# Attention and two MLPs: exponential with row sum on ScalarE from PSUM, and a reordered opening

## What was changed

For all 48 groups the subtraction on VectorE is replaced by a small multiply of the row maximum by minus the scale; ScalarE reads the scores from PSUM and takes the exponential with that bias, once for each of the 4 pairs, with the row sum accumulated in the same instruction. VectorE's row sum goes. A score bank is now free for the next group when the exponentials have read it. In the opening the loads are reordered (queries and keys ahead of the first weights), one filler product goes from each of six groups, and the splitting of the first weights into high and low parts stands later: chunk 0 goes to another place, the others one group later and the last chunk into `up(0)`.

```diff
--- before.py
+++ after.py
@@ -167,7 +167,7 @@
         probs_T = sb("probs_T", [KEYS, PAIRS, P], AT + 24576)
         ident = sb("ident", [P, P], AT + 26624)
         row_max = sb("row_max", [P, 2, PAIRS], AT + 27136)
-        row_sum = sb("row_sum", [P, PAIRS], AT + 27168)
+        row_sum = sb("row_sum", [P, 2, PAIRS], AT + 27168)
         row_inv = sb("row_inv", [P, 2, PAIRS], AT + 27200)
 
         LE = R0 + 45696
@@ -192,9 +192,8 @@
         v_loaded = [sem(f"v_loaded{i}") for i in range(3 + ALONE)]
         scored = sem("scored")
         max_ready = sem("max_ready")
-        centred = sem("centred")
+        bias_ready = sem("bias_ready")
         exped = sem("exped")
-        sum_ready = sem("sum_ready")
         sum_eps = sem("sum_eps")
         inv_ready = sem("inv_ready")
         probs_ready = sem("probs_ready")
@@ -451,6 +450,7 @@
                     if m == 0 and s == 0:
                         store_plain(9)
                         store_plain(10)
+                        load_v(GPS + 2)
                     if m == 0 and s - 2 in PLAIN_AT:
                         store_plain(PLAIN_AT[s - 2])
                     if m == 1:
@@ -495,33 +495,31 @@
 
             load_qk(0)
             load_qk(1)
-            load_qk(2)
-            load_v(0)
-            for n in range(3, 9):
+            for n in range(2, 7):
                 load_qk(n)
                 load_v(n - 2)
-                if n in (4, 6):
-                    load_raw(sp, -1, n // 2 - 2)
-            load_v(7)
-            load_v(8)
+            load_raw(sp, -1, 0)
+            load_qk(7)
+            load_v(5)
+            load_raw(sp, -1, 1)
+            for n in range(8, 11):
+                load_qk(n)
+                load_v(n - 2)
+            load_raw(sp, -1, 2)
+            load_qk(11)
             for n in range(9, GPS):
-                load_qk(n)
                 load_v(n)
-            load_raw(sp, -1, 2)
+            store_plain(0)
+            load_qk(GPS)
             load_raw(sp, -1, 3)
-            load_qk(GPS)
-            store_plain(0)
-            load_qk(GPS + 1)
-            load_raw(sp, -1, 4)
             for n in range(8, GPS):
                 store_plain(2 * n - 15)
                 store_plain(2 * n - 14)
-                if n == 8:
-                    load_qk(GPS + 2)
-                else:
-                    load_v(GPS + n - 9)
-                if n < GPS - 1:
-                    load_raw(sp, -1, n - 3)
+                if n < 10:
+                    load_qk(GPS + n - 7)
+                else:
+                    load_v(GPS + n - 10)
+                load_raw(sp, -1, n - 4)
             up(0)
             down(0)
             up(1)
@@ -553,7 +551,7 @@
             def scores(n):
                 pe.wait_ge(qk_loaded[group_slot(n)], 16 * group_round(n))
                 if n >= 2:
-                    pe.wait_ge(centred, n - 1 if n < GPS else n)
+                    pe.wait_ge(exped, PAIRS * (n - 1 if n <= GPS else n))
                 src = qk_of(n)
                 for h in range(H):
                     p, hh = divmod(h, 2)
@@ -733,7 +731,7 @@
                 if unit_a is not None:
                     plain(unit_a)
                 else:
-                    warm(4)
+                    warm(3)
                 if n + 3 < GPS:
                     scores(n + 3)
                 mix(n)
@@ -749,8 +747,11 @@
         @block.scalar
         def _(act):
             def exponentiate(n):
-                act.wait_ge(centred, n + 1)
-                nc.scalar.activation(probs_of(n), probs_of(n), ACT.Exp, scale=SCALE).then_inc(exped, 1)
+                act.wait_ge(bias_ready, n + 1)
+                for p in range(PAIRS):
+                    nc.scalar.activation(probs_of(n)[:, p, :], ps[:, score_bank(n), p * KEYS:(p + 1) * KEYS], ACT.Exp,
+                                         bias=row_max[:, n % 2, p:p + 1], scale=SCALE,
+                                         accum_out=row_sum[:, n % 2, p:p + 1]).then_inc(exped, 1)
 
             def turned(n):
                 act.wait_ge(probs_turned, n + 1)
@@ -897,6 +898,8 @@
                             bend_plain(PLAIN_AT[s - 1])
                         if s in (0, 2):
                             high_plain(2 + s // 2)
+                        if s == 3:
+                            high_F(7)
                     if split_at(m, s, 0):
                         b, i = split_at(m, s, 0)
                         if b < NB:
@@ -966,7 +969,7 @@
                         if n - ND == 5:
                             load_raw(act, 2, 2)
 
-            FIRST_HIGH = {3: 0, 4: 1, 6: 2, 7: 3, 8: 4, 9: 5, 10: 6, 11: 7}
+            FIRST_HIGH = {6: 1, 7: 2, 8: 3, 9: 4, 10: 5, 11: 6}
             act.wait_ge(half_set, 1)
             nc.scalar.activation(first_act[:], half[:], ACT.Exp)
             exponentiate(0)
@@ -980,6 +983,8 @@
                     bend_plain(unit_b)
                 if n + 2 < GPS:
                     exponentiate(n + 2)
+                if n == 5:
+                    high_F(0)
                 evict_x(n)
                 if n == 5:
                     high_plain(0)
@@ -999,22 +1004,19 @@
                 s = ps[:, score_bank(n), 0:PAIRS * KEYS].rearrange("p (a b) -> p a b", a=PAIRS)
                 dve.wait_ge(scored, n + 1)
                 if n >= 2:
-                    dve.wait_ge(centred, n - 1)
+                    dve.wait_ge(exped, PAIRS * (n - 1))
                 nc.vector.reduce_max(row_max[:, n % 2], s, AX_X).then_inc(max_ready, 1)
                 dve.wait_ge(max_ready, n + 1)
-                nc.vector.tensor_tensor(probs_of(n), s, row_max[:, n % 2].unsqueeze(2).to_broadcast(per_key),
-                                        ALU.subtract).then_inc(centred, 1)
+                nc.vector.tensor_scalar_mul(row_max[:, n % 2], row_max[:, n % 2], -SCALE).then_inc(bias_ready, 1)
 
             def normalise(n):
                 s = probs_of(n)
-                dve.wait_ge(exped, n + 1)
-                nc.vector.reduce_sum(row_sum[:], s, AX_X).then_inc(sum_ready, 1)
-                dve.wait_ge(sum_ready, n + 1)
-                nc.vector.tensor_scalar_add(row_sum[:], row_sum[:], EPS).then_inc(sum_eps, 1)
+                dve.wait_ge(exped, PAIRS * (n + 1))
+                nc.vector.tensor_scalar_add(row_sum[:, n % 2], row_sum[:, n % 2], EPS).then_inc(sum_eps, 1)
                 dve.wait_ge(sum_eps, n + 1)
                 if n >= 2:
                     dve.wait_ge(probs_ready, n - 1)
-                nc.vector.reciprocal(row_inv[:, n % 2], row_sum[:]).then_inc(inv_ready, 1)
+                nc.vector.reciprocal(row_inv[:, n % 2], row_sum[:, n % 2]).then_inc(inv_ready, 1)
                 dve.wait_ge(inv_ready, n + 1)
                 nc.vector.tensor_tensor(s, s, row_inv[:, n % 2].unsqueeze(2).to_broadcast(per_key),
                                         ALU.mult).then_inc(probs_ready, 1)
@@ -1140,6 +1142,8 @@
                         if s == 0:
                             gate_plain(9)
                             gate_plain(10)
+                            low_F(6)
+                        if s == 4:
                             low_F(7)
                         if s - 2 in PLAIN_AT:
                             gate_plain(PLAIN_AT[s - 2])
@@ -1234,7 +1238,7 @@
                             low_2(2, 0)
                             low_2(2, 1)
 
-            FIRST_LOW = {4: 0, 5: 1, 7: 2, 8: 3, 9: 4, 10: 5, 11: 6}
+            FIRST_LOW = {5: 0, 7: 1, 8: 2, 9: 3, 10: 4, 11: 5}
             nc.vector.memset(w_lo[:, CH - 1, 0:3, :].bitcast(F32), 0.0).then_inc(warm_zeroed, 1)
             nc.vector.memset(half[:], 0.5).then_inc(half_set, 1)
             centre(0)
```

## The computation

```python
for c in range(S // 32):                       # left context 16, right context 8
    k_full = concat([mem_k, k[:, :, l_start:r_end]], axis=2)     # 8 memory keys
    scores = scale * q_c @ k_full.T
    a = np.exp(scores - scores.max(-1))
    a = a / (a.sum(-1) + 1e-9)
    out[:, :, c_start:c_end] = a @ v_full
x = out.transpose(0, 2, 1, 3).reshape(B * S, H * D)
h = x @ w_in                                   # first MLP
x = (h * np.clip(h + 3.0, 0.0, 6.0) / 6.0) @ w_out
h = x @ w_in2                                  # second MLP
out = np.maximum(0.01 * h, h) @ w_out2
```

## Where the time went without the edit

| | before |
|---|---|
| median of three runs | 1069.9 us (1068.42 to 1070.18) |
| the profiled execution | 1068.3 us, span 1066.5 us |
| TensorE matmuls busy | 1052.9 us, 99% of the span |
| VectorE busy | 841.0 us, 79% |
| ScalarE busy | 526.6 us, 49% |
| first `plain` product starts | 34.2 us |
| last `plain` product starts | 138.9 us |
| granted TensorE clock | 0.999 of full speed |

### One profiled run, no edit

How to read it: one execution, slowest core, us unless ns; L and a number is a source line. 1 busy time by engine, 2 the same in 40 slices (tenths; PEclk the granted TensorE clock), 3 DMA queues, 4 the chain that set the end, 5 groups by cost and what they waited for, 6 DMA issues and landing times.

```text
span 1066.5 us, 18846 instructions
## 1 busy us (share of the span) xinstructions
PE 1052.9 (99%) x7196; PEld 1025.6 (96%) x7196; DVE 841.0 (79%) x1269; ACT 526.6 (49%) x863; POOL 116.4 (11%) x134
## 2 busy tenths in 40 slices
PE   8999999999999999999999999999999999999998
PEld 6889999999999999999999999999999999999998
DVE  6767899797698996959687999485798987768593
ACT  3545566565577754444444555242455544444441
POOL 0011312000024410000000450000134100000000
PEclk9999999999999999999999999999999999999999
DMA  8766656445258636251612554334367362525201
GB/s 219 210 195 196 210 162 185 152 148 169 98 184 275 202 129 223 93 204 40 203 69 74 190 188 147 121 124 165 136 228 269 119 207 90 192 89 202 95 31 45
DMA packets 91785, 167.41 MB, mean 157 GB/s; under 512 B 8656, under 2 KB 74192, under 8 KB 91184
## 3 DMA queue, kind: packets, MB, share of 16 engines
q1 hardware_dynamic: 87088, 149.42, 42.4%
q10 hardware_dynamic: 4608, 16.78, 4.9%
HBM read 103.25 MB, written 62.91 MB: 156 GB/s over the span
## 4 chain that ended last, share of the span: by engine, by line
PE 92%; DMA 3%; DVE 2%; issue 1%; SPq 0%; ACT 0%; DVEq 0%
PE ps L718 44%; PE ps L651 37%; PE ps L606 6%; PE ps L560 2%; PE ps L583 2%; PE ps L572 2%; DMA first_qk<-in_qk_t 2%; DMA w_raw<-in_w_up 1%; DMA g_dram<-g 1%; DVE s L1110 0%; DVE o L1072 0%; DVE g L1117 0%; DVE w_lo L1024 0%; SPq L401 0%; DVE row_max L1003 0%
## 5 line engine op out<-in xcount | busy, mean ns | idle before, releaser
L718 PE MATMUL ps<-o,w_hi 128*128 128x384 f32 x1792 | 454.5, 334 | 0.4 <-issue 0.4
L651 PE MATMUL ps<-o,w_hi 128*128 128x384 f32 x1568 | 401.7, 337 | 0.7 <-DVE s L1110 0.7
L718 PEld LDWEIGHTS ps<-o,w_hi 128*128 128x128 f32 x1792 | 323.2, 188 | 0.9 <-issue 0.7
L718 PE MATMUL ps<-o,w_lo 128*128 128x384 f32 x896 | 299.3, 334 | 0.0
L839 ACT CAST o<-G 128x768 fp32r<-128x768 f32 x224 | 186.4, 838 | 213.0 <-PE ps L718 193.6
L651 PEld LDWEIGHTS ps<-o,w_hi 128*128 128x128 f32 x1568 | 280.9, 188 | 5.4 <-issue 2.0
L1078 DVE TENSOR_TENSOR o<-G,o 128x768 fp32r<-128x768 f32 x224 | 214.6, 968 | 90.4 <-ACT o L839 90.4
L651 PE MATMUL ps<-o,w_lo 128*128 128x384 f32 x784 | 262.3, 335 | 0.0
L718 PEld LDWEIGHTS ps<-o,w_lo 128*128 128x128 f32 x896 | 168.2, 188 | 0.0
L651 PEld LDWEIGHTS ps<-o,w_lo 128*128 128x128 f32 x784 | 147.2, 188 | 0.0
L1110 DVE TENSOR_TENSOR s<-s,ps 128x384 f32<-128x384 f32 x168 | 90.5, 550 | 56.9 <-PE ps L651 56.6
(11 more groups left out here) (70 smaller groups left out, 1026.4 us busy)
## 6 DMA issues: line engine op xcount, KB each, us to landing
g_dram<-g SPq DMA_DIRECT2D x256, 192.0 KB, 2.0
G<-g_dram SPq DMA_DIRECT2D x128, 384.0 KB, 4.7
qk<-in_qk_t SPq DMA_DIRECT2D x42, 330.0 KB
w_raw<-in_w_up ACTq DMA_DIRECT2D x16, 512.0 KB, 4.2
w_raw<-in_w_down ACTq DMA_DIRECT2D x16, 512.0 KB, 5.0
v_win<-in_v_w SPq DMA_DIRECT2D x42, 192.0 KB, 4.1
x<-d SPq DMA_DIRECT2D x16, 384.0 KB, 2.7
x<-x SPq DMA_DIRECT2D x4, 1536.0 KB, 7.1
```

Source lines behind the costliest of these rows:

```text
L651: last = nc.tensor.matmul(ps[:, u_bank(J, op), 0:TH], wt, ot, start=(n == 0 and op in (1, 2, 5)), stop=(n == 5), skip_group_check=True)
L718: last = nc.tensor.matmul(ps[:, banks.start + e, 0:TH], wt, ot, start=(fresh and c == 0 and i == 0), stop=(c == CH - 1 and i == 2), skip_g ...
```

## Measured

New time over old: 1.0116, so slower.

| | before | after |
|---|---|---|
| median of four executions | 1069.3 us (1068.42 to 1070.18) | 1083.6 us (1078.74 to 1086.6) |
| ratio | | 1.0116, 95% interval 1.0093 to 1.0139 |
| the profiled execution | 1068.3 us | 1081.1 us |
| span | 1066.5 us | 1079.1 us |

A forecast was written before the change was run, and what follows sets the result against it. The prediction took TensorE, busy 99% of the span, as the bound. Savings of 2.0, 1.0 and 2 us, together 5.0, less 1.7 us given back, left net 3.3 us: 1066.6 us, between 1062.5 and 1071.5.

The forecast's parts named there:

- the term for what is given back: Scores waiting until all four exponentials have read the bank, plus ScalarE's 0.6 us more a group between evictions: 1.7 us lost.
- The rival for slower: Long stretch: ScalarE's 0.6 us shows on TensorE in a third of 36 groups, 7.2 us; 1072.1 us; chance of slower 0.20.
- The size of the exponentials: ScalarE's softmax: four exponentials a group at 0.28 us each, 1.1 us a group, replacing one of 523 ns; sum's cost excluded.
- The gain on VectorE: VectorE's softmax work: subtraction and row sum go, a tiny multiply comes; load falls by about 0.9 us a group.
- the 2 us that were forecast: Opening: about half of the transposes' 3.8 us wait for normalised rows goes with the lighter VectorE, 2 us.
- the two terms: Opening: six filler products fewer save 2.0 us; earlier query and key loads save 1.0 us of TensorE's 1.3 us wait.

## Afterwards

### Why the prediction was wrong

The forecast was 3.3 us less, 1066.6 us between 1062.5 and 1071.5; measured were 14.3 us more by the medians (1083.6 us), 1.16% by the recorded ratio (0.93% to 1.39%).

**The main cause is the score bank, held until four exponentials on ScalarE have read it.** In the kernel before, VectorE's subtraction copied the scores out of PSUM and freed the bank. In the change ScalarE frees it. TensorE's scores waited 11.2 us for exponentials, in 9 places of up to 2.4 us; before there was no such wait. In five of the places, 1.00 us each, ScalarE's program had an eviction ahead of the exponentials that waits for the unit TensorE was computing: TensorE waited for ScalarE, which had just been waiting for TensorE. In the longest, 2.4 us, the exponentials began as soon as they could, but VectorE had come late with the row maximum, behind weights whose splitting the change had moved; with the new opening and the old softmax the scores waited 1.4 us at this place. With VectorE's copy put back, and the exponentials and their sums left on ScalarE, the waits for exponentials were gone and 0.88 of the 1.16% with them (1073.0 us). With the order turned round, exponentials ahead of the evictions, and the same load on ScalarE, the waits fell to 5.0 us and the time to 1077.9 us. How the cost of the held bank divides between the place in the order and the length of the exponentials is not shown, as no run had shorter ones from PSUM.

**The step that failed is the term for what is given back.** The prediction named the mechanism, scores that wait until all four exponentials have read the bank, and more work on ScalarE, and put 1.7 us on both, worked out from no row; the one size beside it was a length, 0.6 us more a group. With the new softmax alone and the opening as before, the scores waited 9.1 us and the kernel took 0.86% more. What counted was when ScalarE reached the exponentials and was done with them. Near 117 us the bias lay ready for 1.92 us before ScalarE, which stood at an eviction, took up the first of them, and nothing in the length of an exponential tells that.

**The rival for slower had the right sign and nearly the size of the softmax's part, but not the path.** It let ScalarE's added 0.6 us a group show through in a third of the 36 groups of the long stretch, 7.2 us, and took the opening's 5.0 us off that: 1072.1 us, which lay outside the range given. The softmax alone waited 9.1 us. Where the bank is free, no cost of the added work shows: with the bank freed by VectorE, ScalarE still had 29.5 us more of it than before, and the kernel was as fast as with the new opening alone (ratios 1.0028 and 1.0026), though the row sum that VectorE saves there is in that number too. Where the bank is held the length does count: with exponentials 0.87 us shorter, most of a wait of 1.00 us would be gone (an estimate from the lengths below).

**The size of the exponentials was too small.** 0.28 us each and 1.1 us a group were estimated, without the cost of the sum. Measured were 0.34 us, another 0.20 us to read the sum, partly overlapped, and 1.39 us from the first start to the last end of a group. That is 0.87 us a group more than before, 42 us in 48 groups, about the 41 us that ScalarE gained; to the loss it adds that the bank is held longer. The Trainium skill, page "ScalarE: Activation LUTs", section "What ACT_TABLE_LOAD costs", gives 280 ns plus 0.833 ns a column for an activation with a bias from memory and 93 ns less without that operand; an estimate by these figures is 360 ns and 266 ns for 96 columns. The traces agree roughly, with 338 ns from PSUM with the bias and 273 ns from SBUF without.

**The gain on VectorE came, and was outweighed.** VectorE's work fell by 0.86 us a group, where 0.9 was forecast. The waits of the transposes for normalised rows fell from 3.8 to 0.3 us, more than the 2 us that were forecast. The scores' waits stood in their place.

**The opening did not pay 3.0 us.** Fewer filler products, which only keep TensorE running, and the earlier loads of queries and keys were to bring 2.0 and 1.0 us. With the opening alone TensorE's busy time fell by 2.7 us, but its idle time grew by 1.5: the waits for queries and keys went from 1.3 to 2.5 us, and the scores waited 1.7 us for VectorE in the place of 0.3, behind the moved splitting of weights. At the full clock it took 1067.4 us against 1068.3, a gain within the scatter. With the fillers put back the wait for queries and keys was 0.5 us: in that execution the earlier loads did nearly what was forecast, and without the fillers TensorE waited where it had computed them. As far as single executions show, the two terms bought the same time in part and should not have been added.

**The clock took more.** TensorE, idle more between 20 and 32 us, was often granted half its clock behind that. With the opening alone the median became 0.26% slower (0.04% to 0.47%), 1071.0 us and more in each execution whose mean clock was below 0.997. With the fillers put back the opening alone was at 1.0005 (0.9990 to 1.0021), but in the whole change they brought nothing (1083.2 us). What exactly puts the clock at risk there is open. The two halves, 0.86% for the softmax and 0.26% for the opening, add up to the 1.16% of both within their intervals.

### What to carry to other kernels

Moving an operation to an idle engine moves the release of its input buffer too. Before the lengths are summed, look at what stands ahead of it in that engine's program: if that waits for the producer of the buffer, the producer will wait for itself. A short copy by an engine that comes by in time can be worth more than the work it costs: here 0.56 us a group on VectorE, and 10.6 us of the kernel. Where there is no such engine, try the releasing instruction ahead of the evictions in the order, which took 5.7 us off here. And work that fills a wait and the shortening of that same wait are one saving, not two.

### What the runs showed of the hardware

An activation that accumulates a row sum appears as two instructions on ScalarE, ACTIVATE and ACTIVATION_READ_ACCUMULATOR; the second took 203 ns (190 ns in the kernel that reads SBUF). Four pairs of them over 96 columns started every 0.32 us and took 1.39 us, where one exponential over all 384 columns took 0.52 us.

The granted clock fell to 0.50, 1.2 of 2.4 GHz, after TensorE had been busy 5.83 of 10 us between 20 and 30 us, and in another kernel after 2.07 of 4 us. But in the opening alone TensorE was busy less, 1.67 of 4 us between 26 and 30 us, with no fall behind it, and one and the same kernel (the opening alone) had a mean clock of 1.000 in one execution and 0.994 in another, 1067.4 and 1076.3 us. Between 50 and 1060 us it fell only in kernels whose scores wait for exponentials: once in the change and once with the exponentials first, three times in the change with its fillers back, each time right behind such a wait of 1.4 to 2.4 us, but never with the softmax alone, which has waits of up to 2.0 us. These are single profiled executions, so they show that such a wait can be followed by a fall, not how often. The Trainium skill, page "TensorE: Matmul & The Clock Gate", section "What's actually happening", says that the clock is gated between these two levels by how busy the engine has been; the traces agree with the levels and with the direction.
